# The residual of the token stage taken from attention's transposed output and scaled by broadcast reciprocals; weight pieces loaded behind later pairs

## The diff under test

- The residual is no longer turned on TensorE in the 16 groups (48 turns). ScalarE writes attention's transposed output, unscaled, to `xT`; VectorE multiplies `xT` by the reciprocals (eight operations of 128x768), and adds it to the sum of each group from PSUM into `xs` (16 of 128x384), from which ScalarE makes the high part and VectorE the low one.
- The reciprocals must vary along the free dimension for that. All 96 columns of `recip` are turned once on TensorE, copied, written to DRAM (96 rows of 512 B), and read back by eight transfers, each spread over 64 partitions (393 KB written to SBUF by each).
- X is still turned back and scaled for the A1 product, through six rotating buffers (`xq`).
- Of the first eleven pieces, one is loaded before the attention loop, and two behind each of pairs 2 to 6; GpSimd splits them between batches. The splits of the channel stage's first weights move: four pieces during the groups (one in four), the other eight behind hidden blocks 0 to 3; later pieces follow behind hidden blocks 4 to 11.

The general path, which these inputs do not take, is changed to match and left out of the diff.

```diff
@@ -72,19 +72,22 @@
         den = fixed("den", [P, 2, PB, 2, 2], F32)
-        recip = fixed("recip", [P, 2, PB, 2, 2], F32)
+        recip = fixed("recip", [P, P], F32)
+        recip_row = fixed("recip_row", [P, P], F32)
         stats = fixed("stats", [P, 6], F32)
...
+        XS, XQ = 4, 6
         at_x = base + 2 * KB
...
         xr = region(at_x + 48 * KB)
-        X32 = xr("X32", [P, B * NT, D], F32)
+        xT = xr("xT", [P, HP, B * S], F32)
         wt1 = [xr(f"wt1_{x}", [P, NT, TOK], F32R) for x in "hl"]
         wt2 = [xr(f"wt2_{x}", [P, TB, S], F32R) for x in "hl"]
+        xs = region(at_x + 72 * KB)("xs", [P, XS, HALF], F32)
         xr = region(at_x)
...
@@ -145,6 +148,8 @@
         glob_dist = scratch("glob_dist", [P, P], F32)
+        recip_b = region(at_b + 24 * KB)("recip_b", [P, PAIRS, S], F32)
...
@@ -249,6 +265,7 @@
+        recip_rows = nc.dram_tensor("recip_rows", (PAIRS, 2, PB * 2 * P), F32).ap()
         wt1_v = w_tok1.rearrange("(k p) n -> p k n", p=P)
...
@@ -388,10 +405,23 @@
+        def behind_pair(n):
+            return range(2 * n - 3, min(2 * n - 1, EARLY_END))
         def place(i):
...
             return n, n % 2, j, n // HP, n % HP
+        def x_cols(i):
+            n, buf, j, b, hp = place(i)
+            return hp, b * S + 2 * j * P
+        def recip_of(n):
+            return recip[:, n * 4 * PB:(n + 1) * 4 * PB].rearrange("p (h j u) -> p h j u", h=2, j=PB)
...
@@ -416,6 +446,9 @@
             return 4 + (n % 4 if n < NT else n % 2)
+        C1_LATE = {f: (C2_END + 4 + 2 * f, C2_END + 5 + 2 * f) for f in range(4)}
+        BEHIND = {f: (C1_END + 2 * f - 8, C1_END + 2 * f - 7) if f < 8 else (C1_END + f,) for f in range(4, FB)}
+        assert C2_END + 12 == C1_END and C1_END + FB == WI_END
         WSP_EARLY = {8: (WSP, WSP + 1), 9: (WSP + 2, WSP + 3), 10: (WSP + 4,), 11: (WSP + 5,)}
...
@@ -440,8 +473,7 @@
             load_v(1)
-            for s in range(EARLY_END):
-                load_piece(sp, s)
+            load_piece(sp, 0)
             sp.wait_ge(flag_ready, 1)
...
@@ -451,7 +483,23 @@
                     load_v(n)
+                    for s in behind_pair(n):
+                        load_piece(sp, s)
+                for s in range(EARLY_END, EARLY_END + SLOTS):
+                    load_piece(sp, s)
+                sp.wait_ge(recip_copied, 1)
+                sp.dma_start(recip_rows.rearrange("n h (t q) -> (n h t) q", q=P), recip_row[0:PAIRS * 4 * PB, :])\
+                    .then_inc(recip_out, 16)
+                sp.wait_ge(recip_out, 16)
+                sp.wait_ge(attention_done, 1)
+                for m in range(4):
+                    for h in range(2):
+                        sp.dma_start(recip_b[Dh * h:Dh * (h + 1), 2 * m:2 * m + 2, :],
+                                     recip_rows[2 * m:2 * m + 2, h, :].partition_broadcast(Dh))\
+                            .then_inc(recip_landed[m], 16)
             with sp.Else():
+                for s in range(1, EARLY_END):
+                    load_piece(sp, s)
                 with sp.Fori(0, B) as b:
...
@@ -514,29 +565,31 @@
-            def split_batch(G):
+            def split_batch(G, src):
...
                 cols = slice(hp * P, (hp + 1) * P)
-                pool.tensor_copy(Xh[:, tiles, cols], X32[:, tiles, cols]).then_inc(x_hi, 1)
+                pool.tensor_copy(Xh[:, tiles, cols], src).then_inc(x_hi, 1)
                 pool.wait_ge(x_hi, G + 1)
-                pool.tensor_tensor(Xl[:, tiles, cols], X32[:, tiles, cols], Xh[:, tiles, cols].bitcast(F32),
+                pool.tensor_tensor(Xl[:, tiles, cols], src, Xh[:, tiles, cols].bitcast(F32),
                                    ALU.subtract).then_inc(x_lo, 1)
...
-            def first_pieces():
-                for s in range(EARLY_END):
-                    split_hi(pool, s)
-                    split_lo(pool, s)
+            def first_piece(s):
+                split_hi(pool, s)
+                split_lo(pool, s)
             with pool.If(fast):
-                first_pieces()
+                first_piece(0)
                 for G in range(BATCHES):
                     pool.wait_ge(x_written, G + 1)
-                    split_batch(G)
+                    split_batch(G, xq[:, G % XQ, :, :])
+                    if G % PB == PB - 1 and G // PB + 1 >= 2:
+                        for s in behind_pair(G // PB + 1):
+                            first_piece(s)
             with pool.Else():
...
@@ -619,8 +674,13 @@
                 act.wait_ge(o_ready, 2 * w + 2)
-                wait(act, xt_ready, w)
-                act.activation(oT[:, :, :], ps[:, OT, :].rearrange("p (u k) -> p u k", u=4), ACT.Copy).then_inc(ot_copied, 1)
+                (hp, at), (hp1, at1) = x_cols(2 * w), x_cols(2 * w + 1)
+                if hp == hp1:
+                    last = act.activation(xT[:, hp, at:at + 4 * P], ps[:, OT, :], ACT.Copy)
+                else:
+                    act.activation(xT[:, hp, at:at + 2 * P], ps[:, OT, 0:2 * P], ACT.Copy)
+                    last = act.activation(xT[:, hp1, at1:at1 + 2 * P], ps[:, OT, 2 * P:4 * P], ACT.Copy)
+                last.then_inc(ot_copied, 1)
...
@@ -639,6 +699,8 @@
                     copy_out(w)
+                act.wait_ge(recip_turned, 1)
+                act.activation(recip_row[0:PAIRS * 4 * PB, :], ps[0:PAIRS * 4 * PB, 3, 0:P], ACT.Copy).then_inc(recip_copied, 1)
             with act.Else():
...
@@ -656,19 +725,21 @@
                 act.wait_ge(a1_ready, n + 1)
+                if n == 0:
+                    wait_lo(act, EARLY_END - 1)
                 act.activation(A1[0][:, b, tb, :], ps[:, n, :], ACT.Relu).then_inc(a1_hi, 1)
...
                 b, db, half = n // (2 * DB), n // 2 % DB, n % 2
-                act.wait_ge(ring_ready, n + 1)
-                act.activation(UT[0][:, db, b * S + half * HALF:b * S + (half + 1) * HALF],
-                               ps[:, 4 + n % 4, 0:HALF], ACT.Copy).then_inc(ring_hi, 1)
+                act.wait_ge(sum_ready, n + 1)
+                act.activation(UT[0][:, db, b * S + half * HALF:b * S + (half + 1) * HALF], xs[:, n % XS, :], ACT.Copy)\
+                   .then_inc(ring_hi, 1)
                 if n == 0:
                     act.wait_ge(a1_ready, B * TB)
-                if C2_END + n < C1_END:
-                    split_hi(act, C2_END + n)
+                if n % 4 == 1:
+                    split_hi(act, C2_END + n // 4)
...
@@ -683,6 +754,8 @@
                     act.activation(R[0][:, f % 3, :], ps[:, 4 + f % 4, :], ACT.Relu).then_inc(ring_hi, 1)
+                    for s in C1_LATE.get(f, ()) if c == 0 else ():
+                        split_hi(act, s)
                     for s in WSP_EARLY.get(f, ()) if c == NCH - 1 else ():
...
@@ -842,23 +915,24 @@
+                cols = slice(n * 4 * PB, (n + 1) * 4 * PB)
                 dve.wait_ge(probs_ready, 4 * PB * (n + 1))
-                dve.tensor_scalar(recip[:, n % 2, :, :, :], den[:, n % 2, :, :, :], 1e-09, None, ALU.add)\
+                dve.tensor_scalar(recip_of(n), den[:, n % 2, :, :, :].rearrange("p j u h -> p h j u"), 1e-09, None, ALU.add)\
                    .then_inc(den_ready, 1)
                 dve.wait_ge(den_ready, 2 * n + 1)
-                dve.reciprocal(recip[:, n % 2, :, :, :], recip[:, n % 2, :, :, :]).then_inc(den_ready, 1)
+                dve.reciprocal(recip[:, cols], recip[:, cols]).then_inc(den_ready, 1)
                 dve.wait_ge(den_ready, 2 * n + 2)
...
                 n, buf, j, b, hp = place(i)
-                tile = b * NT + 2 * j
                 dve.wait_ge(xt_ready, i // 2 + 1)
+                wait(dve, x_lo, i - XQ + 1)
                 o = i % 2 * 2 * P
-                dve.tensor_tensor(X32[:, tile:tile + 2, hp * P:(hp + 1) * P].rearrange("p t (h d) -> p t h d", h=2),
+                dve.tensor_tensor(xq[:, i % XQ, :, :].rearrange("p t (h d) -> p t h d", h=2),
                                   ps[:, XT, o:o + 2 * P].rearrange("p (t h d) -> p t h d", t=2, h=2),
-                                  recip[:, n % 2, j, :, :].unsqueeze(3).broadcast_to([P, 2, 2, Dh]), ALU.mult)\
-                   .then_inc(x_written, 1)
+                                  recip_of(n)[:, :, j, :].rearrange("p h u -> p u h").unsqueeze(3)
+                                  .broadcast_to([P, 2, 2, Dh]), ALU.mult).then_inc(x_written, 1)
...
@@ -946,11 +1020,19 @@
+            def scale(n):
+                if n % 2 == 0:
+                    dve.wait_ge(recip_landed[n // 2], 32)
+                x = xT[:, n % HP, n // HP * S:(n // HP + 1) * S]
+                dve.tensor_tensor(x, x, recip_b[:, n, :], ALU.mult).then_inc(x_scaled, 1)
...
@@ -962,16 +1044,32 @@
                     split_lo(dve, EARLY_END + n)
+                if n in (1, 2):
+                    with dve.If(fast):
+                        if n == 1:
+                            dve.wait_ge(xt_ready, TWINS)
+                        for m in range(HP):
```

(101 more changed lines are left out.)

## The computation

```python
def _attn_ref(q, k, v, n_global, n_local):
    ...
    scores = np.where(keep, scores, -1000000000.0)
    scores = scores - np.max(scores, axis=-1, keepdims=True)
    a = np.exp(scores)
    a = a / (np.sum(a, axis=-1, keepdims=True) + 1e-09)
    return np.matmul(a, v).astype(np.float32)

def _moe_ref(x, w_tok1, w_tok2, w_ch1, w_ch2):
    xt = x.transpose(0, 2, 1)
    h = np.maximum(xt @ w_tok1, 0.0) @ w_tok2        # token stage
    u = x + h.transpose(0, 2, 1)                     # its residual
    h2 = np.maximum(u @ w_ch1, 0.0) @ w_ch2          # channel stage
    return (u + h2).astype(np.float32)

def _moe2_ref(x, w_in, w_spatial, b_spatial, w_out):
    ...                                              # gated block with w_in, w_spatial, w_out
    return (gated @ w_out).astype(np.float32)

def reference(**kwargs):
    ...
    x = np.ascontiguousarray(attn_out.transpose(0, 2, 1, 3)).reshape(B, S, H * D)
    x = _moe_ref(x=x, **moe_kwargs)
    return _moe2_ref(x=x, **moe2_kwargs)
```

## The kernel as it stood

| | us |
|---|---|
| median of 3 runs (469.36 to 471.28) | 469.81 |
| profiled execution, its own time | 471.41 |
| profiled execution, span in the trace | 469.6 |
| TensorE busy | 458.5 (98%) |
| VectorE / ScalarE / GpSimd busy | 186.1 / 157.1 / 119.0 |
| attention, up to the last score matmuls | 0 to 74 |
| A1 of the token stage | 81 to 99.5 |
| the 16 groups of the token stage | 99.5 to 121.9 |
| channel stage and gated block | 121.9 to the end |

### Its profile

How to read it: one execution, slowest core, us unless ns; L and a number is a source line. 1 busy time by engine, 2 the same in 40 slices (tenths; PEclk the granted TensorE clock), 3 DMA queues, 4 the chain that set the end, 5 groups by cost and what they waited for, 6 DMA issues and landing times.

```text
span 469.6 us, 6851 instructions
## 1 busy us (share of the span) xinstructions
PE 458.5 (98%) x2616; PEld 396.0 (84%) x2616; DVE 186.1 (40%) x493; ACT 157.1 (33%) x405; POOL 119.0 (25%) x137
## 2 busy tenths in 40 slices
PE   5899999999999999999999999999999999999997
PEld 3778888899888888888888888888999898899985
DVE  6868887236411211511113311335882045214220
ACT  5959888347211110311111211323522123312112
POOL 7897334414132221400002200002670003300000
PEclk9989999999999999999999999999999999999999
DMA  8955563026121111000000000203000100100012
GB/s 304 381 212 184 207 234 121 24 68 198 54 86 46 45 45 46 0 1 0 0 1 0 1 0 0 68 0 124 1 1 1 68 0 1 67 1 0 1 45 89
DMA packets 13905, 32.04 MB, mean 68 GB/s; under 512 B 1584, under 2 KB 3376, under 8 KB 13872
## 3 DMA queue, kind: packets, MB, share of 16 engines
q1 hardware_dynamic: 13584, 30.88, 19.1%
q10 hardware_dynamic: 288, 0.72, 0.4%
HBM read 28.44 MB, written 3.15 MB: 67 GB/s over the span
## 4 chain that ended last, share of the span: by engine, by line
PE 93%; SPq 3%; DMA 2%; ACT 1%; issue 0%; DVE 0%; DVEq 0%; ACTq 0%
PE ps L389 26%; PE ps L388 26%; PE ps L387 26%; PE ps L1082 4%; PE ps L1097 4%; PE ps L1145 3%; PE ps L1126 3%; DMA kk<-in_k_pairs 2%; SPq L368 2%; PE ps L1221 1%; ACT prob L607 1%; SPq L435 0%; SPq L430 0%; ACT probT L615 0%; SPq L446 0%
## 5 line engine op out<-in xcount | busy, mean ns | idle before, releaser
L993 DVE SCALAR_TENSOR_TENSOR R_l<-ps,R_h 128x512 fp32r<-128x512 f32 x36 | 24.9, 691 | 132.0 <-ACT R_h L685 132.0
L685 ACT ACTIVATE R_h<-ps 128x512 fp32r<-128x512 f32 x36 | 21.4, 595 | 131.6 <-PE ps L389 131.6
L566 POOL TENSOR_TENSOR UT_l<-xsum,UT_h 128x512 fp32r<-128x512 f32 x12 | 16.9, 1421 | 132.4 <-ACT UT_h L676 132.4
L607 ACT ACTIVATE prob<-prob,neg_max 128x256 f32<-128x256 f32 (+1 forms) x96 | 45.9, 480 | 10.9 <-DVE neg_max L833 10.9
L387 PE MATMUL ps<-R_h,wc2a 128*128 128x512 f32 x96 | 37.3, 389 | 0.0
L388 PE MATMUL ps<-R_l,wc2a 128*128 128x512 f32 x96 | 37.3, 389 | 0.0
L389 PE MATMUL ps<-R_h,wc2a 128*128 128x512 f32 x96 | 37.3, 389 | 0.0
L833 DVE CUSTOM_DVE_ANT_0 prob<-ps,bias 128x256 f32<-128x256 f32 (+1 forms) x96 | 32.8, 398 | 8.9 <-PE ps L1097 8.9
L1097 PE MATMUL ps<-kk,qT 64*128 64x256 f32 (+1 forms) x192 | 25.9, 414 | 7.5 <-DMA qT<-in_q_pairs 5.1
L389 PE MATMUL ps<-wsp_h,Vn_l 128*128 128x384 f32 x96 | 32.1, 334 | 0.0
L387 PE MATMUL ps<-wsp_h,Vn_h 128*128 128x384 f32 x96 | 32.1, 334 | 0.0
(11 more groups left out here) (149 smaller groups left out, 1113.2 us busy)
## 6 DMA issues: line engine op xcount, KB each, us to landing
vv<-in_v_pairs SPq DMA_DIRECT2D x8, 704.0 KB, 4.3
kk<-in_k_pairs SPq DMA_DIRECT2D x7, 704.0 KB, 6.6
staged<-in_moe_w_ch SPq DMA_DIRECT2D x19, 256.0 KB, 2.9
out<-out_sb SPq DMA_DIRECT2D x12, 256.0 KB, 2.0
qT<-in_q_pairs SPq DMA_DIRECT2D x7, 384.0 KB, 5.0
staged<-in_moe_w_spatial SPq DMA_DIRECT2D x9, 256.0 KB, 2.7
staged<-in_moe_w_in SPq DMA_DIRECT2D x8, 256.0 KB, 2.6
staged<-in_moe_w_tok SPq DMA_DIRECT2D x6, 256.0 KB, 9.5
```

What stands on the lines that cost most here:

```text
L566: pool.tensor_tensor(u, xsum[:, i % 2, :], UT[0][:, d, bass.ds(c * CH, CH)].bitcast(F32), ALU.subtract).then_inc(x2_lo, 1)
L607: act.activation(p, p, ACT.Exp, bias=neg_max[:, i % 2, u, h:h + 1], scale=-1.0, accum_out=den[:, n % 2, j, u, h:h + 1]).then_inc(probs_rea ...
L685: act.activation(R[0][:, f % 3, :], ps[:, 4 + f % 4, :], ACT.Relu).then_inc(ring_hi, 1)
L993: dve.scalar_tensor_tensor(out=R[1][:, f % 3, :], in0=ps[:, 4 + f % 4, :], scalar=0.0, in1=R[0][:, f % 3, :].bitcast(F32), op0=ALU.max, op ...
```

## Measured

The kernel now needs 0.73% more time.

| | before | after |
|---|---|---|
| median, us | 469.81 | 473.94 |
| lowest to highest of 17 runs, us | 469.34 to 471.28 | 471.36 to 476.5 |
| profiled execution: its own time / span, us | 471.41 / 469.6 | 471.66 / 469.8 |
| TensorE / VectorE busy, us | 458.5 / 186.1 | 455.0 / 204.1 |
| first matmul of the 16 groups (a turn before, a product after), us | 99.53 | 97.46 |

The ratio of after to before is 1.0073, with a 95% interval of 1.0057 to 1.0089: about 3.4 us slower, where 7.5 us faster was forecast.

What follows compares the result with a forecast made beforehand. TensorE was taken to bound the kernel nearly from wall to wall: 469.8 - 3.9 (keys in time) - 5.3 (turns) + 1.7 (VectorE's pace, added turn) = 462.3 us, range 458.3 to 467.0.

Steps and rivals of the forecast that it cites:

- 3.6 us of gain forecast: Token stage, residual: 5.3 us gained by dropping the turns, less 1.7 us for VectorE's slower pace and the added turn.
- The third pair's keys would be in time: Attention start: keys issued right after pair 0's scores, ten weight pieces behind later pairs, end TensorE's wait; about 3.9 us gained.
- 1.5 us of that were for a low clock of TensorE: Attention, 7.4 us after the 2.4 us wait for keys: a granted clock of 0.80 costs some 1.5 us.
- Turns hold the chain for 5.3 us: Token stage: three turns hold each group 0.33 us; sixteen groups give 5.3 us and leave groups of 1.06 us.
- The reciprocals move at 382 GB/s: Beside A1: the reciprocals' 3.1 MB take 8 us at 382 GB/s.
- the same transfers at 73 GB/s and a time of 490 us: Spread transfers crawl, last lands 43 us after its start, token stage ends 24 us later; slower by over 0.5%: 0.06.
- VectorE would be free for the first sum about 2 us after the first group: Token stage: four banks cover this delay but not all of VectorE's slower pace; 1 to 2 us lost.
- VectorE's extra 7.3 us of scaling: Eight scalings of 768 columns, about 0.95 us each, lie beside A1's 18 us, starting only behind its second block.

## Looking back

### Why the prediction was wrong

The forecast was 462.3 us (458.3 to 467.0), faster with a chance of 0.86. The kernel took 473.94 us, 0.73% more than before. It is slower because the reciprocals reach VectorE too late: with the eight spread transfers and their waits taken out, the changed kernel took 470.29 us instead of 473.94 us, a ratio to before of 0.9992 instead of 1.0073, and its token stage 19.9 us instead of 24.4 us. That it is not faster even so has two more causes: the gain expected in attention did not come (the new loading order alone took 470.76 us, a ratio of 1.0012, 0.9991 to 1.0034), and the token stage without the transfers is still 3.3 us longer than its 16 groups of 1.04 us need. By the ratios, some 10.9 us lie between forecast and measurement: about 4.5 us in the loading order (3.9 us of gain forecast, 0.6 us of loss measured, within noise of none) and about 6.5 us in the residual (3.6 us of gain forecast, 2.9 us of loss measured with that half alone). Of the latter some 3.7 us go with the spread transfers.

- **The third pair's keys would be in time, worth 3.9 us.** They were in time. The step missed that the pieces were not taken away but put in front of other keys. SyncE's queue issues in order: values of the third pair, two pieces, then the keys of the fourth, and the same before those of the sixth and the eighth. With the loading order alone TensorE waited three times for keys, 3.0 us in all, where before it waited once for 2.4 us. With the pieces issued ahead of a pair's values, and so no longer in front of the next pair's keys, there was no such wait, and the kernel took 467.25 us. So the mechanism holds, and its full worth is about 2.7 us.
- **1.5 us of that were for a low clock of TensorE.** The size was right for the execution that was profiled, but most executions have no such loss. The trace of before had a granted clock of 0.80 for 7.4 us behind its wait, and that execution took 471.41 us. Of 31 timed executions of the same kernel, 18 had a mean granted clock of 0.999 or more and took 469.2 to 470.1 us; the other 13, at 0.992 to 0.996, took 470.7 us or more. The median, from which the gain was subtracted, is one of the first kind. The kernel with only the residual changed had nearly the same wait (2.1 us), with a clock of 1.00 over the same 7.4 us. A loss seen in one execution was booked against the median of all.
- **Turns hold the chain for 5.3 us.** Right by the trace: groups without turns follow each other 1.04 us apart, against 1.39 us before.
- **The reciprocals move at 382 GB/s, 8 us, beside the first products of the token stage (A1).** This is the step that made the kernel slower. The first transfer was issued at 84.5 us and the last landed at 102.8 us, 18.3 us for 3.1 MB. The eight issues took 6.3 us of SyncE's queue, the first pair of transfers landed 8.0 us after the first issue, and the others 3.4 us apart, 230 GB/s at a DMA share of 1.03. The figure of 382 GB/s was from a window of other transfers, at a share of 1.06; why the spread ones move less at the same share was not tried. The prediction named this route, the same transfers at 73 GB/s and a time of 490 us: the mechanism was right, at a third of the measured rate, and it was given a chance of 0.06 together with all other ways to a slower kernel. In "DMA: Bandwidth & Descriptors", section "Rules for kernel authors", the Trainium skill says that two transfers to disjoint halves of the partitions share the same engines and serialize, and advises one of 128 partitions. The trace shows the four pairs of halves landing one after another; it does not part the two halves of a pair, and one transfer of 128 partitions was not tried.
- **VectorE would be free for the first sum about 2 us after the first group, and 1 to 2 us would be lost.** With the transfers it was 7 us after the first group's end. Four banks hold four groups, so TensorE stood for 4.3 us, ran at a clock of 0.57 for 4 us (about 1.6 us: eleven matmuls 0.32 instead of 0.17 us apart), and stood 1.4 us more for a weight split in the same queue. That is 7.3 us of the 7.8 us lost in a stage that should have been 16.6 us long. Only without the transfers was VectorE ready 2.4 us after that end, about as forecast, and even then the stage lasted 19.9 us instead of the forecast 18.4 us or so. There TensorE stood 2.8 us for the last of four weight splits. With VectorE's share of these splits given to GpSimd the time stayed at 470.28 us: ScalarE makes the high part behind a late sum, and each split on GpSimd stretches one of VectorE's subtractions by 0.6 us. So the split keeps to the pace of the sums; which of its late start and its pace counts more stays open.
- **VectorE's extra 7.3 us of scaling** are not the loss by themselves. Without the scalings, but with the transfers, the changed kernel took 471.82 us, 2.1 us less and not 7.3.

The two halves add up: 0.62% for the residual alone and 0.12% for the loading order alone, against 0.73% together. Why the kernel after spreads over 471.4 to 476.5 us is open in part. The late keys vary from one execution to the next (0.8, 2.1, 2.2, 2.5 and 3.0 us in five traces with that order), but they are not the whole of it: with the old loading order and only the residual changed, ten executions still spread over 471.7 to 475.7 us, and the slowest of both kernels have the lowest mean granted clock (0.988, against 0.996 in the fastest).

### What to carry to other kernels

When work is moved off the bounding engine, write down when the replacement's data lands, not only what its operations cost; here the last of eight spread loads landed 18 us after the first was issued, and four banks of slack covered only the first four groups. A load taken out of the way of one buffer stands in front of another in the same queue: look at what is issued right behind its new place, and put what is wanted last behind what is wanted first. When work is moved between VectorE and GpSimd, look at what the one does to the other's operations at the same time. Check a loss read from a profiled execution against how far that execution lies from the median before booking it as a gain.

### What the runs showed of the hardware

- Transfers that spread DRAM rows of 3072 B over 64 partitions landed at 230 GB/s (8 x 0.393 MB, a DMA share of 1.03), with the DMA engines as busy as in the window that moved 382 GB/s before (1.06).
- A subtraction of 128x384 on VectorE with both inputs in SBUF took 0.54 to 0.56 us, and 1.17 to 1.19 us when it started while GpSimd split a piece (1.3 to 1.5 us). In the kernel before, where one input of the same subtraction lies in PSUM, it took 0.56 us beside such splits too.
- TensorE's granted clock fell after waits of 4.3 us (0.57 for the next 4 us), 3.4 us (0.65 from 121 to 125 us) and 2.8 us (0.78 over the same window), and after one of 2.4 us (0.80 for 7.4 us), but not after one of 2.1 us. Matmuls of 384 columns start 0.32 us apart in the 4 us behind the longest wait and 0.17 us otherwise, which are the 1.2 and the 2.4 GHz level. The Trainium skill's page "TensorE: Matmul & The Clock Gate", section "What's actually happening", names these two levels, and the trace agrees. So a wait can cost more than its length: the 4.3 us one cost about 5.9 us, an estimate from the eleven slow starts.
- The same kernel can lose that in some executions and not in others: before, 13 of 31 executions had a mean granted clock of 0.992 to 0.996 and took 470.7 us or more, the other 18 469.2 to 470.1 us.
